# Attention and two MLPs on one core: the two product banks of the second MLP signalled separately, the last step's output tiles counted singly, three output buffers

**Trace summary.** One profiled execution on the slowest core, in us unless ns is written; L12 is line 12 of the kernel. 1 busy time (PEld: TensorE's weight loads), 2 busy tenths in 40 slices (PEclk: granted clock), 3 DMA queues, 4 the chain that ended last, 5 costly groups with the idle time before them and its releaser, 6 DMA issues.

```text
span 1028.2 us, 17649 instructions
## 1 busy us (share of the span) xinstructions
PE 994.5 (97%) x7112; PEld 938.2 (91%) x7112; DVE 447.4 (44%) x874; ACT 390.0 (38%) x983; POOL 58.1 (6%) x72
## 2 busy tenths in 40 slices
PE   6799999999999999999999999999999999999997
PEld 5689999999999999999999898998998998998996
DVE  5678665656656565655455432112112112112111
ACT  5567454544545454544454322212212212212211
POOL 2100210002110021100000000000000000000000
PEclk7599999999999999999999999999999999999999
DMA  8354310112211112010154400100100100100000
GB/s 192 98 144 132 84 41 19 42 42 66 63 26 42 42 48 83 18 42 19 32 177 129 141 1 1 62 1 1 62 1 1 62 1 1 62 1 1 31 1 31
DMA packets 99393, 52.46 MB, mean 51 GB/s; under 512 B 60944, under 2 KB 93424, under 8 KB 99312
## 3 DMA queue, kind: packets, MB, share of 16 engines
q1 hardware_dynamic: 98272, 51.06, 17.7%
q10 hardware_dynamic: 1040, 0.29, 0.1%
HBM read 41.89 MB, written 9.44 MB: 50 GB/s over the span
## 4 chain that ended last, share of the span: by engine, by line
PE 86%; ACT 6%; DVE 5%; issue 2%; DMA 1%; POOL 0%; SPq 0%; ACTq 0%; DVEq 0%
PE bank L632 29%; PE bank L602 17%; PE bank L588 17%; PE bank L646 14%; ACT sml L684 2%; PE bank L556 1%; PE bank L501 1%; PE bank L507 1%; PE bank L539 1%; PE bank L549 1%; ACT smp L675 1%; PE bank L525 1%; PE bank L481 1%; DVE wx L897 1%; ACT kT L663 1%
## 5 line engine op out<-in xcount | busy, mean ns | idle before, releaser
L632 PE MATMUL bank<-x_hi,wx 128*128 128x384 f32 x1152 | 305.9, 336 | 6.5 <-DVE x_lo L907 4.0
L602 PE MATMUL bank<-g_hi,wx 128*128 128x288 f32 x1024 | 232.1, 302 | 0.3 <-DVE o_sb L925 0.3
L588 PE MATMUL bank<-wx 128*128 128x288 f32 x1536 | 231.1, 299 | 0.8 <-ACT relu L749 0.8
L632 PEld LDWEIGHTS bank<-x_hi,wx 128*128 128x128 f32 x1152 | 209.3, 188 | 12.0 <-issue 9.1
L588 PEld LDWEIGHTS bank<-wx 128*128 128x128 f32 x1536 | 212.1, 190 | 4.6 <-ACT relu L749 1.0
L632 PE MATMUL bank<-x_lo,wx 128*128 128x384 f32 x576 | 192.9, 335 | 0.0
L602 PEld LDWEIGHTS bank<-g_hi,wx 128*128 128x128 f32 x1024 | 171.5, 188 | 4.2 <-issue 0.5
L965 DVE TENSOR_TENSOR prod<-bank,a_sb 128x384 f32<-128x384 f32 x72 | 40.2, 558 | 306.6 <-ACT a_sb L804 306.6
L602 PE MATMUL bank<-g_lo,wx 128*128 128x288 f32 x512 | 151.5, 296 | 0.0
L804 ACT ACTIVATE a_sb<-bank 128x384 f32<-128x384 f32 x72 | 35.4, 492 | 300.6 <-PE bank L632 300.6
L646 PE MATMUL bank<-wx,p_hi 128*128 128x512 f32 x432 | 134.4, 392 | 0.0
(11 more groups left out here) (61 smaller groups left out, 824.9 us busy)
## 6 DMA issues: line engine op xcount, KB each, us to landing
vnat<-in_v SPq DMA_DIRECT2D x32, 144.0 KB
o_transposed<-o_sb SPq DMA_DIRECT2D x8, 576.0 KB, 3.2
o_raw<-o_transposed SPq DMA_DIRECT2D x6, 768.0 KB, 4.6
out<-y SPq DMA_DIRECT2D x18, 256.0 KB, 2.2
natq<-in_q SPq DMA_DIRECT2D x63, 72.0 KB, 2.1
natk<-in_k SPq DMA_DIRECT2D x31, 144.0 KB, 2.8
vwin<-in_v SPq DMA_DIRECT2D x64, 51.0 KB
raw<-in_moe_w_a SPq DMA_DIRECT2D x12, 256.0 KB, 3.0
```

Of the source, the lines that this page charges most:

```text
L588: mm = nc.tensor.matmul(HB[:, 0:HALF], wi(w, kd, f), xs(x, c % 2)[:, kd], start=(kd == 0 and j == 0), stop=(kd == KD - 1 and j == 2))
L602: mm = nc.tensor.matmul(ACC[o][:, 0:HALF], wo(w, f, o), g[:, slot % GB, :], start=(f == 0 and j == 0), stop=(f == F1 - 1 and j == 2))
L632: mm = nc.tensor.matmul(dst[:, 0:CH2], wab(w, f, j * KD + kd), x[:, kd, :], start=(kd == 0 and m == 0), stop=(kd == KD - 1 and m == 2))
```

**Timings so far.**

| quantity | value |
|---|---|
| time, median of 3 runs (lowest, highest) | 1031.51 us (1029.91, 1031.6) |
| the profiled execution: its time, and its span | 1030.03 us, 1028.2 us |
| TensorE matmuls busy | 994.5 us (97% of the span) |
| TensorE weight loads busy | 938.2 us (91%) |
| VectorE, ScalarE, GpSimd busy | 447.4, 390.0, 58.1 us |
| mean granted TensorE clock | 0.98 of full speed |
| chain that ended last, by engine | PE 86%, ACT 6%, DVE 5%, issue 2%, DMA 1% |

**Reference program.**

```python
# q, k, v: (4, 8, 576, 64); x: (2304, 512); all float32
def attn(q, k, v):            # pooled by 4 along the sequence, plus a band |i-j| < 4
    out_d = sm_attn(q_d, k_d, v_d)                 # q_d, k_d, v_d: means of 4 tokens
    out_up = np.repeat(out_d, 4, axis=2)
    scores = np.where(mask, scale * q @ k.T, -1e9)
    attn = softmax(scores)                         # row sums + 1e-9
    return out_up + attn @ v

def _moe_ref(x, w_in, w_out, s, b):                # d_ff 2048
    h = x @ w_in
    r = np.maximum(h, 0.0)
    g = s * (r * r) + b
    return g @ w_out

def _moe2_ref(x, w_a, w_b, w_out):                 # d_ff 1536
    a = x @ w_a
    b = x @ w_b
    return (a * b) @ w_out

def reference(...):
    x = attn(q, k, v).transpose(0, 2, 1, 3).reshape(2304, 512)
    return _moe2_ref(_moe_ref(x, ...), ...)
```

**Patch.**

- `up_2` signals `a_done` behind the 12 matmuls of a, and `b_done` behind those of b, in place of one `ab_ready` behind all 24. Before writing bank a it waits only for ScalarE's copy of the last a (`a_ready`), and before bank b for VectorE's product (`pr_ready`); before, it waited for the product ahead of both.
- ScalarE's copy of a waits for `a_done` alone; VectorE's product waits for that copy and for `b_done`.
- In a chunk's last step (f = 11), `down_2` signals `y_done` behind each of its three tiles; in the other steps `p_used` behind the third. `take_y` waits tile by tile, and `p_free` picks the right one of the two semaphores for the reuse of `p_hi`.
- `y` has three buffers and three store semaphores in place of two, one for each tile of a chunk; the spacer behind it is 512 elements per partition shorter, so the buffers after it keep their addresses.

```diff
--- before.py
+++ after.py
@@ -104,8 +104,8 @@
         o_raw = sb(second, "o_raw", [P, KD, CH2])
         a_sb = sb(second, "a_sb", [P, 2, CH2])
         prod = sb(second, "prod", [P, 2, CH2])
-        y = sb(second, "y", [P, 2, DM])
-        sb(second, "under_o_sb", [P, 1600])
+        y = sb(second, "y", [P, 3, DM])
+        sb(second, "under_o_sb", [P, 1088])
         p_hi = sb(second, "p_hi", [P, GB, CH2], f32r)
         p_lo = sb(second, "p_lo", [P, GB, CH2], f32r)
         second.close()
@@ -214,14 +214,16 @@
         oraw_in = sem("oraw_in")
         x2h = sem("x2h")
         x2l = sem("x2l")
-        ab_ready = sem("ab_ready")
+        a_done = sem("a_done")
+        b_done = sem("b_done")
         a_ready = sem("a_ready")
         pr_ready = sem("pr_ready")
         ph_ready = sem("ph_ready")
         pl_ready = sem("pl_ready")
         p_used = sem("p_used")
         y_ready = sem("y_ready")
-        y_stored = [sem("y_stored0"), sem("y_stored1")]
+        y_stored = [sem(f"y_stored{j}") for j in range(TT)]
+        y_done = sem("y_done")
 
         def past(eng, semaphore, count):
             if count > 0:
@@ -437,8 +439,8 @@
 
             def store_y(c, tt):
                 sp.wait_ge(y_ready, TT * c + tt + 1)
-                sp.dma_start(out[c * CH2 + tt * P:c * CH2 + (tt + 1) * P, :], y[:, tt % 2, :])\
-                  .then_inc(y_stored[tt % 2], 16)
+                sp.dma_start(out[c * CH2 + tt * P:c * CH2 + (tt + 1) * P, :], y[:, tt, :])\
+                  .then_inc(y_stored[tt], 16)
 
             for f in range(EARLY2 + RB):
                 load_block2(f)
@@ -451,8 +453,8 @@
                     load_o(c + 1)
                 for tt in range(TT):
                     store_y(c, tt)
-            sp.wait_ge(y_stored[0], 16 * NC2 * 2)
-            sp.wait_ge(y_stored[1], 16 * NC2)
+            for tt in range(TT):
+                sp.wait_ge(y_stored[tt], 16 * NC2)
 
         @block.tensor
         def _(pe):
@@ -622,8 +624,8 @@
                 if c == 0:
                     pe.wait_ge(w2_hi, f + 1)
                     pe.wait_ge(w2_lo, f + 1)
-                past(pe, pr_ready, F2 * c + f)
                 for j, dst in enumerate((A_BANK, B_BANK)):
+                    past(pe, (a_ready, pr_ready)[j], F2 * c + f)
                     for kd in range(KD):
                         if f == 0 and j == 0:
                             pe.wait_ge(x2h, KD * c + kd + 1)
@@ -631,21 +633,27 @@
                         for m, (w, x) in enumerate(((HI, x2_hi), (HI, x2_lo), (LO, x2_hi))):
                             mm = nc.tensor.matmul(dst[:, 0:CH2], wab(w, f, j * KD + kd), x[:, kd, :],
                                                   start=(kd == 0 and m == 0), stop=(kd == KD - 1 and m == 2))
-                mm.then_inc(ab_ready, 1)
+                    mm.then_inc((a_done, b_done)[j], 1)
+
+            def down_2_tile(c, f, tt):
+                if f == 0 and c == 0:
+                    pe.wait_ge(acc_taken, KD // 2 * NCH)
+                    pe.wait_ge(acc_taken_v, KD // 2 * NCH)
+                elif f == 0:
+                    pe.wait_ge(y_ready, TT * (c - 1) + tt + 1)
+                for m, (w, x) in enumerate(((HI, p_hi), (LO, p_hi), (HI, p_lo))):
+                    mm = nc.tensor.matmul(ACC[tt], x[:, f % GB, tt * P:(tt + 1) * P], rows2(w, f),
+                                          start=(f == 0 and m == 0), stop=(f == F2 - 1 and m == 2))
+                return mm
 
             def down_2(c, f):
                 pe.wait_ge(pl_ready, F2 * c + f + 1)
                 for tt in range(TT):
-                    if f == 0:
-                        if c == 0:
-                            pe.wait_ge(acc_taken, KD // 2 * NCH)
-                            pe.wait_ge(acc_taken_v, KD // 2 * NCH)
-                        else:
-                            pe.wait_ge(y_ready, TT * (c - 1) + tt + 1)
-                    for m, (w, x) in enumerate(((HI, p_hi), (LO, p_hi), (HI, p_lo))):
-                        mm = nc.tensor.matmul(ACC[tt], x[:, f % GB, tt * P:(tt + 1) * P], rows2(w, f),
-                                              start=(f == 0 and m == 0), stop=(f == F2 - 1 and m == 2))
-                mm.then_inc(p_used, 1)
+                    mm = down_2_tile(c, f, tt)
+                    if f == F2 - 1:
+                        mm.then_inc(y_done, 1)
+                    elif tt == TT - 1:
+                        mm.then_inc(p_used, 1)
 
             for step in range(NC2 * F2):
                 up_2(*divmod(step, F2))
@@ -740,7 +748,7 @@
 
             def split_o_hi(c, kd):
                 act.wait_ge(oraw_in, 16 * c + 16)
-                past(act, ab_ready, F2 * c)
+                past(act, b_done, F2 * c)
                 nc.scalar.activation(x2_hi[:, kd], o_raw[:, kd], ACT.Copy).then_inc(x2h, 1)
 
             def take_relu(slot):
@@ -788,10 +796,18 @@
             take_acc(NCH - 1)
 
             def take_y(c):
-                act.wait_ge(p_used, F2 * c + F2)
                 for tt in range(TT):
-                    past(act, y_stored[tt % 2], 16 * (2 * c + tt // 2 if tt % 2 == 0 else c))
-                    nc.scalar.activation(y[:, tt % 2, :], ACC[tt], ACT.Copy).then_inc(y_ready, 1)
+                    act.wait_ge(y_done, TT * c + tt + 1)
+                    past(act, y_stored[tt], 16 * c)
+                    nc.scalar.activation(y[:, tt, :], ACC[tt], ACT.Copy).then_inc(y_ready, 1)
+
+            def p_free(step):
+
+                c, f = divmod(step, F2)
+                if f == F2 - 1:
+                    act.wait_ge(y_done, TT * (c + 1))
+                else:
+                    act.wait_ge(p_used, (F2 - 1) * c + f + 1)
 
             for c in range(NC2):
                 if c > 0:
@@ -799,11 +815,12 @@
                         split_o_hi(c, kd)
                 for f in range(F2):
                     step = F2 * c + f
-                    act.wait_ge(ab_ready, step + 1)
+                    act.wait_ge(a_done, step + 1)
                     past(act, pr_ready, step - 1)
                     nc.scalar.activation(a_sb[:, f % 2, :], bank[:, 0, 0:CH2], ACT.Copy).then_inc(a_ready, 1)
                     act.wait_ge(pr_ready, step + 1)
-                    past(act, p_used, step - GB + 1)
+                    if step >= GB:
+                        p_free(step - GB)
                     nc.scalar.activation(p_hi[:, f % GB, :], prod[:, f % 2, :], ACT.Copy).then_inc(ph_ready, 1)
                     if c == 0 and EARLY2 + f < F2:
                         split_w2_hi(EARLY2 + f)
@@ -961,6 +978,7 @@
                 for f in range(F2):
                     step = F2 * c + f
                     dve.wait_ge(a_ready, step + 1)
+                    dve.wait_ge(b_done, step + 1)
                     past(dve, ph_ready, step - 1)
                     nc.vector.tensor_tensor(prod[:, f % 2, :], bank[:, 1, 0:CH2], a_sb[:, f % 2, :], ALU.mult)\
                       .then_inc(pr_ready, 1)
```

**Outcome.** Faster: a run takes 0.82% less time than it did.

The changed kernel takes 1021.96 us (median of 4, 1021.06 to 1022.32) against 1030.85 us for the kernel before; the ratio is 0.9918, 95% interval 0.9906 to 0.993, so 8.9 us less. Timed once more on another occasion it took 1022.18 us against 1030.08 us, ratio 0.9923 (0.9906 to 0.9939), 7.9 us less.

A forecast was written before the change was run, and what follows sets the result against it. The second MLP was taken as bound by TensorE, waiting only at five chunk changes, 4.0 us in all. Savings of 2.7 us there and 2.7 us at the end, summed as 5.3, gave 1031.5 - 5.3 = 1026.2 us, range 1024.4 to 1028.9.

The forecast's parts named there:

- The step that failed: Second MLP, within a chunk: copy of a and product hide under nine down matmuls, so TensorE gains nothing there.
- Earlier release gains nothing: Second MLP, within a chunk: releasing bank a earlier gains nothing, since ScalarE is the one that waits.
- The chunk changes: Five chunk changes, second MLP: product starts 0.53 us earlier, wait falls from 0.80 to about 0.27; 2.7 us saved.
- The end: Last output copies: single counting and a third buffer start the third copy at about 1022.54, last store 2.7 us earlier.
- Signals and waits in TensorE's stream are free: TensorE's stream: extra waits and signals should cost nothing, being satisfied long before.
- the prediction's case for a slower kernel: Between a's and b's matmuls: new wait breaks weight-load overlap, 0.11 us in 72 steps, 7.9 us, 1034.1 us; slower 0.04.

The follow-up runs named there:

- the kernel without these waits: Changed kernel, with the next chunk's first input slice split ahead of the last product's high and low parts: 1020.17 us, ratio to before 0.9906.

**Why the prediction was wrong.**

The prediction was 1026.2 us, a gain of 5.3 us within 1024.4 to 1028.9; measured were 1021.96 us, 8.9 us less than the kernel before (7.9 us when both were timed again). The direction and two of the places were right. A third was missed, and it is the larger part of the error: of the 4.2 us between forecast and measurement, 2.5 are the places (7.8 us in the traces against 5.3), 1.1 lie ahead of the second MLP, and some 0.65 are that the forecast started from 1031.5 us, while the kernel before measured 1030.85 us in the comparison.

**The main cause of the outcome.** The change saves 7.8 us in three places, as the traces show them: 3.0 us in the first chunk of the second MLP, where TensorE stopped twice to wait for the product of a and b, 2.3 us at the five changes from one chunk to the next, and 2.5 us at the very end, where the last of three output copies waited for a buffer. With the two banks' signals and releases alone the stretch of the second MLP's up matmuls went from 452.9 to 447.5 us and the end stayed; with the third buffer and the tiles counted singly alone the stretch stayed at 452.9 us and the end went from 12.2 to 9.7 us.

**The step that failed: "within a chunk the copy of a and the product hide under the nine matmuls of the down projection, so an earlier release of bank a gains nothing there".** That is the prediction's ground for counting no gain inside a chunk, and it holds only where there are down matmuls. They run two steps behind, so in the first chunk between steps 0 and 1 and between 1 and 2 there are none. TensorE waited twice 1.26 us for the product, and lost 1.5 us each time with the break in the spacing. The five waits that the prediction counted stand in a list that begins at 600 us (it has 66 of the 72 copies of a), and the second MLP begins at 563 us: the first chunk's start was outside it. The page of before already had it: TensorE's idle time ahead of the up matmuls was 6.5 us there, of which 4.0 were the chunk changes. With the two banks signalled and released separately in the first chunk alone the stretch from the first to the last up matmul was 449.4 us in place of 452.9; 3.5 us came from that chunk, 3.0 of them from these two waits and 0.5 from the first chunk change.

**Earlier release gains nothing.** Wrong for the same reason. With the release alone (each bank written again as soon as its own reader is done, one signal behind both) the stretch was 451.7 us, 1.2 us less; with the two signals alone 449.7 us, 3.2 us less; with both 5.3 to 5.4 us less. Of each wait of 1.26 us in the first chunk the release alone leaves 0.67 us and the signals alone 0.81 us, so part of the gain comes only from both.

**The chunk changes, 5 x 0.53 = 2.7 us.** The product was to start when the copy of a used to. The mechanism was right: with a copied under b, the product and all behind it start earlier, and the waits fell from 0.80 to 0.33 us. The size is 0.47 us each, 2.3 us, because the product now waits for b's signal and starts 0.43 us behind the start of the last b matmul, where the copy used to start after 0.37.

**The end, 2.7 us.** The third output copy was to start as the last matmul ends, and the last store to go out that much earlier. Nearly right: 2.5 us. The third copy does start as the last matmul ends, and its store lands 2.1 us behind it, as before. From the end of the copy to the end of the span it is 1019.3 - 1016.73 = 2.6 us in place of 2.4; about half of the difference lies behind the landing. With three buffers alone the end was 1.2 us shorter, with single counting alone 1.3 us; they add up.

**Signals and waits in TensorE's stream are free.** Right, as far as the traces tell: the named waits explain the whole difference of the stretch (3.0 + 2.3 of 5.3 us), and the steps that had no wait take 6.27 us on average in both kernels. So nothing is left for 72 more waits and signals, and the prediction's case for a slower kernel (0.11 us lost in each step) did not occur.

**The remaining 1.1 us** of the first comparison lie ahead of the second MLP, where the kernels are the same (563.1 and 562.0 us). They are no effect of the change: the same changed kernel profiled again started its second MLP at 563.2 us. They go with TensorE's clock between 50 and 60 us, below: the up matmuls of the first MLP took 513.2 us in the trace of the kernel before and 511.6 us in that of the changed one, which had started them 0.6 us later.

**What to carry to other kernels.**

Before a steady state's verdict ("hidden under the down matmuls") is used, look at the iterations where the pipeline fills: the work that hides the latency is missing there. Read the waits of the whole stage from its first instruction, and check that the waits that you name add up to the page's total for that line. Where a buffer is both signalled too late and released too late, mend both: here 1.2 and 3.2 us alone were 5.3 us together. And a stop of TensorE here cost 0.2 us more than its idle time in the profile.

**What the runs showed of the hardware.**

**TensorE's clock at the start moves the time in steps of about 1.5 us.** In all thirteen traces the stretch of the first MLP's up matmuls had one of three lengths, and it went with the granted clock between 55 and 60 us: 511.6 us at 1.00, 513.1 to 513.3 us at 0.66 to 0.70, 514.4 to 514.5 us at 0.50 or 0.51. From the 97th of these matmuls on, at about 80 us, the rest took 477.3 or 477.4 us in all thirteen, so the whole difference arises before. 1.0 is 2.4 GHz, 0.5 is 1.2 GHz. Two executions of the same changed kernel fell on different steps. Busy time by engine, granted clock, share of the transfer engines and GB/s in the two slices, first of the changed kernel, then of the same kernel profiled again, then of the kernel with the banks' half of the change alone:

```profile
50.00:55.00 5.00, 4.22 (x30) 4.01 (x31) 4.63 (x9) 3.57 (x7) 0.66 (x1) 0.66 0.30 97
55.00:60.00 5.00, 5.00 (x60) 4.59 (x55) 3.37 (x8) 2.87 (x7) 0.00 (x0) 1.00 0.93 259
```

```profile
50.00:55.00 5.00, 2.85 (x32) 2.48 (x33) 4.64 (x9) 3.55 (x6) 0.66 (x1) 0.96 0.29 93
55.00:60.00 5.00, 5.00 (x45) 4.48 (x42) 1.96 (x5) 1.78 (x5) 0.00 (x0) 0.70 0.92 257
```

```profile
50.00:55.00 5.00, 2.85 (x30) 2.48 (x30) 4.64 (x9) 3.55 (x6) 0.66 (x1) 0.92 0.25 83
55.00:60.00 5.00, 5.00 (x35) 4.50 (x33) 1.36 (x4) 1.38 (x4) 0.00 (x0) 0.50 0.96 262
```

TensorE is idle for part of the time until about 55 us (2.85 or 4.22 of 5.00 us busy in the slice before), and busy throughout from then on; at half the clock it gets through 32 to 36 matmuls in these 5 us, at full clock through 51 to 60, of mixed shapes. What picks the step in an execution was not tried. The Trainium skill, page "TensorE: Matmul & The Clock Gate", section "What's actually happening", says that how many matmuls run at the low clock differs from run to run of the same kernel; these traces agree. For a change of a few us this means comparing stretches behind it, not spans: behind about 563 us the kernel before and the three kernels that change only the end agree to 0.1 us (452.9).

**A stop of TensorE costs more than its idle time.** Where the profile shows 1.26 us idle, the last matmul before and the first after are 1.60 us apart in place of 0.17, and the next follows after 0.25: 1.5 us. The profile counts a matmul here as busy for 0.34 us, while in the stream the next one starts 0.17 us behind it: that is 0.17 us of the 0.25 that the idle time leaves out, and the slower second matmul is the other 0.08. At a chunk change of the changed kernel 0.33 us idle cost 2.7 / 5 = 0.54 us, as the kernel without these waits showed.

**A 256 KB store needs 2.1 us from the end of its copy to its landing, and longer when it is issued 0.49 us behind another.** With the tiles counted singly and two buffers the copy ended at about 1020.8 us and the landing released the next copy at 1022.96. With three buffers and one count for all tiles the three last stores were issued 0.49 us apart and landed 2.02, 2.22 and 2.43 us behind their issue; in the changed kernel they were issued 0.68 us apart and landed after 2.02, 2.07 and 2.05 us, though they overlapped too. The Trainium skill, page "DMA: Bandwidth & Descriptors", section "Latency and other measured facts", puts most of a transfer's fixed cost of about 2 us down to the round trip to the target memory; the 2.1 us here hold the moving of the 256 KB as well, and no run here separates the parts.
